# Decay attention in front of two mixing layers: order of the first loads, w_theta split in two pairs, causal mask from a triangle made on the chip

**Profile.** One profiled execution on the slowest core, in us unless ns is written; L12 is line 12 of the kernel. 1 busy time (PEld: TensorE's weight loads), 2 busy tenths in 40 slices (PEclk: granted clock), 3 DMA queues, 4 the chain that ended last, 5 costly groups with the idle time before them and its releaser, 6 DMA issues.

```text
span 378.7 us, 6029 instructions
## 1 busy us (share of the span) xinstructions
PE 367.9 (97%) x2490; PEld 343.7 (91%) x2490; DVE 185.8 (49%) x267; ACT 131.8 (35%) x213; POOL 114.4 (30%) x82
## 2 busy tenths in 40 slices
PE   6699999999999999999999999999999999999996
PEld 4577787878999999999999998898899999999996
DVE  3857885665597243111364551551360238267514
ACT  3156756667573301211141422455227211202100
POOL 4644985613899300000033510129015000000000
PEclk9899999999999999999999999999999999999999
DMA  8945363440244200000002220005000000000314
GB/s 283 392 159 190 115 224 113 166 143 0 85 151 128 85 29 0 0 2 0 2 28 85 84 83 2 0 2 166 28 2 0 2 0 0 3 1 2 130 37 166
DMA packets 15292, 29.21 MB, mean 77 GB/s; under 512 B 1824, under 2 KB 4000, under 8 KB 15264
## 3 DMA queue, kind: packets, MB, share of 16 engines
q1 hardware_dynamic: 14544, 27.92, 21.7%
q10 hardware_dynamic: 720, 0.89, 0.7%
HBM read 25.67 MB, written 3.15 MB: 76 GB/s over the span
## 4 chain that ended last, share of the span: by engine, by line
PE 90%; issue 3%; POOL 2%; DVE 2%; DMA 1%; ACT 1%; ACTq 0%; POOLq 0%
PE bank L442 55%; PE ypair L442 19%; PE bank L417 8%; PE ypair L391 2%; PE bank L350 2%; PE bank L404 1%; PE bank L365 1%; DMA table<-in_tables 1%; PE ypair L381 1%; DVE wtheta_lo L660 1%; POOL ks L813 1%; POOL qs L801 1%; POOL zr L820 0%; DVE am L679 0%; POOL cmask L840 0%
## 5 line engine op out<-in xcount | busy, mean ns | idle before, releaser
L442 PE MATMUL bank<-wtok,ring 128*128 128x384 f32 x432 | 78.6, 334 | 0.0
L442 PEld LDWEIGHTS bank<-wtok,ring 128*128 128x128 f32 x432 | 75.3, 188 | 0.1
L442 PE MATMUL bank<-wsg_hi,ring 128*128 128x384 f32 x144 | 38.3, 334 | 0.0
L826 POOL TENSOR_TENSOR win_lo<-stage,win_hi 128x512 fp32r<-128x512 f32 x8 | 13.2, 1661 | 74.6 <-ACT win_hi L597 74.6
L697 DVE TENSOR_TENSOR ring<-x,ring 128x768 fp32r<-128x768 f32 x16 | 16.7, 1048 | 31.3 <-ACT ring L581 31.3
L581 ACT ACTIVATE ring<-x 128x768 fp32r<-128x768 f32 x16 | 13.5, 846 | 46.3 <-PE bank L442 46.3
L442 PE MATMUL ypair<-wtok,ring 128*128 128x384 f32 x144 | 28.5, 334 | 0.0
L826 POOL TENSOR_TENSOR wtok<-stage,wtok 128x768 fp32r<-128x768 f32 x12 | 25.6, 2162 | 7.5 <-ACT wtok L597 7.5
L697 DVE TENSOR_TENSOR ring<-zi,ring 128x512 fp32r<-128x512 f32 x12 | 16.0, 1355 | 23.0 <-ACT ring L581 23.0
L442 PEld LDWEIGHTS bank<-wsg_hi,ring 128*128 128x128 f32 x144 | 26.1, 188 | 0.0
L442 PEld LDWEIGHTS ypair<-wtok,ring 128*128 128x128 f32 x144 | 25.3, 188 | 0.0
(11 more groups left out here) (108 smaller groups left out, 746.0 us busy)
## 6 DMA issues: line engine op xcount, KB each, us to landing
q_in<-in_qT SPq DMA_DIRECT2D x12, 256.0 KB, 3.8
kT_in<-in_kT SPq DMA_DIRECT2D x12, 256.0 KB, 4.0
outT<-x SPq DMA_DIRECT2D x16, 192.0 KB, 1.9
k_in<-in_k SPq DMA_DIRECT2D x11, 256.0 KB, 4.2
v_in<-in_v SPq DMA_DIRECT2D x11, 256.0 KB, 2.7
stage<-in_w_tok_rT SPq DMA_DIRECT2D x6, 384.0 KB, 4.9
stage<-in_w_tok_iT SPq DMA_DIRECT2D x6, 384.0 KB, 3.2
stage<-in_w_sgT SPq DMA_DIRECT2D x6, 384.0 KB, 2.9
```

What stands on the lines that cost most here:

```text
L442: mm = pe.matmul(banks[n][:, 0:cols], still[a], move[w], start=(k == 0 and j == 0), stop=(k == p.k - 1 and j == 2))
L826: pool.tensor_tensor(lo, stage[:, (n + DT) % STAGE, 0:src.shape[1]], hi, ALU.subtract).then_inc(w_ready, 1)
```

**Old kernel.**

| what | value |
|---|---|
| time before, median of 3 runs | 382.71 us (381.51 to 382.84) |
| profiled execution, its own time | 380.43 us |
| its span | 378.7 us |
| TensorE matmul (PE) busy | 367.9 us, 97% |
| VectorE (DVE) busy | 185.8 us, 49% |
| ScalarE (ACT) busy | 131.8 us, 35% |
| GpSimd (POOL) busy | 114.4 us, 30% |
| mean granted TensorE clock | 0.995 of full speed |

**Reference program.**

```python
# attention
for t in range(S):
    state = gamma[None, :, None, None] * state + np.einsum('bhd,bhe->bhde', k[:, :, t], v[:, :, t])
    y[:, :, t] = scale * np.einsum('bhd,bhde->bhe', q[:, :, t], state)
# first layer, x = y with heads side by side (B, S, 512)
theta = x @ w_theta
zr, zi = x * np.cos(theta), x * np.sin(theta)
u = x + w_tok_r @ zr + w_tok_i @ zi          # per batch
u = u + np.maximum(u @ w_ch, 0.0)
# second layer
h = gelu_tanh(u @ w_in); a, v = halves(h)
v_s = w_sg @ (layer_norm(v) * g_ln) + b_sg   # per batch
out = u + (a * v_s) @ w_out
```

**Change tried.** Chunk 1's four tiles and v of chunk 0 are loaded on the SyncE queue in front of w_theta; the ScalarE queue loads the tables first and no longer v. The copies and splits of w_theta are cut in two pairs: one after the masks of chunk 0, one after those of chunk 1. GpSimd makes a 0/1 triangle before any load has landed, and VectorE multiplies it by the decay to get `cmask`, where before VectorE spread the decay and GpSimd cut the triangle out of it.

```diff
--- before.py
+++ after.py
@@ -124,6 +124,7 @@
         cos = a2.take("cos", [P, 2, D])
         qdec = a2.take("qdec", [P, PAIRS, P])
         cmask = a2.take("cmask", [P, 2, PAIRS, P])
+        causal = a2.take("causal", [P, P])
 
         banks = [ctx.enter_context(nc.psum_tensor(f"bank{n}", [P, BANK], F32)) for n in range(4)]
         ypair = ctx.enter_context(nc.psum_tensor("ypair", [P, 2, BANK], F32))
@@ -140,7 +141,8 @@
 
         qdec_in = sem("qdec_in")
         tables_in = sem("tables_in")
-        cmask_filled = sem("cmask_filled")
+        causal_filled = sem("causal_filled")
+        causal_ready = sem("causal_ready")
         cmask_ready = sem("cmask_ready")
         ident_in = sem("ident_in")
         late_in = sem("late_in")
@@ -313,10 +315,11 @@
                 sp.dma_start(stage[:, slot, 0:src.shape[1]], src).then_inc(stage_in[slot], 16)
 
             load_scores(0)
+            sp.dma_start(v_in[:, 0, :], v[0, 0]).then_inc(v_arrived[0], 16)
+            load_scores(1)
+            load_values(1)
             for n in range(DT):
                 load_weight(n)
-            load_scores(1)
-            load_values(1)
             for i in range(IN_SLOTS, NCH):
                 load_scores(i)
                 load_values(i)
@@ -521,13 +524,12 @@
 
         @block.scalar
         def _(act):
+            act.dma_start(table[:, :], tables).then_inc(tables_in, 16)
             act.dma_start(qdec[:, :, :], q_decay).then_inc(qdec_in, 16)
-            act.dma_start(table[:, :], tables).then_inc(tables_in, 16)
             act.dma_start(k_in[:, 0, :], k[0, 0]).then_inc(k_arrived[0], 16)
-            act.dma_start(v_in[:, 0, :], v[0, 0]).then_inc(v_arrived[0], 16)
             act.dma_start(ident[:, :], identity).then_inc(ident_in, 16)
 
-            for n in range(DT):
+            def round_wtheta(n):
                 act.wait_ge(stage_in[n], 16)
                 act.activation(wtheta_hi[:, n, :], stage[:, n, 0:D], ACT.Copy).then_inc(wtheta_hi_ready, 1)
 
@@ -599,6 +601,9 @@
             for i in range(NCH + 2):
                 if 1 <= i <= NCH:
                     store_x(i - 1)
+                if i < 2:
+                    round_wtheta(2 * i)
+                    round_wtheta(2 * i + 1)
                 if i >= 3:
                     sine(i - 3)
                 if i >= 2:
@@ -648,17 +653,17 @@
             dve.memset(cos[:, 0, 0:WARM_COLS], 0.0).then_inc(warm_zeroed, 1)
 
 
+            dve.wait_ge(causal_ready, 1)
             dve.wait_ge(tables_in, 16)
             for r in range(2):
-                for j in range(2):
-                    decay = mdec[:, 4 * j + 2 * r:4 * j + 2 * r + 2]
-                    dve.tensor_copy(cmask[:, r, 2 * j:2 * j + 2, :], decay.unsqueeze(2).broadcast_to([P, 2, P])).then_inc(cmask_filled, 1)
-
-            def split_wtheta():
-                for n in range(DT):
-                    dve.wait_ge(wtheta_hi_ready, n + 1)
-                    dve.tensor_tensor(wtheta_lo[:, n, :], stage[:, n, 0:D], wtheta_hi[:, n, :],
-                                      ALU.subtract).then_inc(wtheta_ready, 1)
+                decay = mdec[:, r * PAIRS:(r + 1) * PAIRS].unsqueeze(2).broadcast_to([P, PAIRS, P])
+                dve.tensor_tensor(cmask[:, r, :, :], causal[:, :].unsqueeze(1).broadcast_to([P, PAIRS, P]), decay,
+                                  ALU.mult).then_inc(cmask_ready, 1)
+
+            def split_wtheta(n):
+                dve.wait_ge(wtheta_hi_ready, n + 1)
+                dve.tensor_tensor(wtheta_lo[:, n, :], stage[:, n, 0:D], wtheta_hi[:, n, :],
+                                  ALU.subtract).then_inc(wtheta_ready, 1)
 
             def split_x(i):
                 xT = x[:, :, i * P:(i + 1) * P]
@@ -728,8 +733,9 @@
                     mask(i, 1)
                     if i % CHUNKS < CHUNKS - 1:
                         state(i)
-                if i == 0:
-                    split_wtheta()
+                if i < 2:
+                    split_wtheta(2 * i)
+                    split_wtheta(2 * i + 1)
                 if i >= 3:
                     magnitude(i - 3)
                     imaginary(i - 3)
@@ -787,6 +793,10 @@
 
         @block.gpsimd
         def _(pool):
+            pool.memset(causal[:, :], 1.0).then_inc(causal_filled, 1)
+            pool.wait_ge(causal_filled, 1)
+            pool.affine_select(out=causal[:, :], in_=causal[:, :], compare_op=ALU.is_ge, fill=0.0, base=0,
+                               pattern=[[1, P]], channel_multiplier=-1).then_inc(causal_ready, 1)
             pool.memset(minus_half[:, :], -0.5).then_inc(half_ready, 1)
             pool.memset(half_pi[:, :], float(np.pi / 2)).then_inc(half_ready, 1)
 
@@ -835,10 +845,6 @@
                 pool.tensor_tensor(rstd[:, s], veps[:, s], minus_half[:, :], ALU.pow).then_inc(rstd_ready, 1)
 
             scale_q(0)
-            for r in range(2):
-                pool.wait_ge(cmask_filled, 2 * r + 2)
-                pool.affine_select(out=cmask[:, r, :, :], in_=cmask[:, r, :, :], compare_op=ALU.is_ge, fill=0.0, base=0,
-                                   pattern=[[0, PAIRS], [1, P]], channel_multiplier=-1).then_inc(cmask_ready, 1)
             scale_k(0)
             for i in range(NCH + 2):
                 if i + 1 < NCH:
@@ -882,7 +888,8 @@
     slots = np.arange(PAIRS)
     pair_gamma = gamma[4 * (slots[None, :] // 2) + 2 * row_half[:, None] + slots[None, :] % 2]
     q_decay = pair_gamma[:, :, None] ** (t + 1) / np.sqrt(HD)
-    m_decay = gamma[None, :] ** -(t[:, None] + 1.0)
+    by_half = gamma.reshape(2, 2, 2).transpose(1, 0, 2).reshape(H)
+    m_decay = by_half[None, :] ** -(t[:, None] + 1.0)
     k_decay = [gamma[None, :] ** -(P * c + t[:, None] + 1.0) for c in range(C)]
     state_decay = [pair_gamma ** (P * (c + 1.0)) for c in range(C - 1)]
     tables = np.concatenate([m_decay, *k_decay, *state_decay, moe2_g_ln.reshape(D // P, P).T], axis=1)
```

**Outcome.** Run time went down by 0.96%.

The kernel after took 378.38 us, median of 12 executions (376.67 to 381.06), against 382.68 us for the kernel before in the same comparison (380.8 to 383.1): a ratio of 0.9904, 95% interval 0.9874 to 0.9933. It is 4.3 us faster by the medians, 3.7 us by the ratio; 2.4 us were forecast.

A forecast was written before the change was run, and what follows sets the result against it. TensorE, full from about 18 us on, sets the time, so only the wait before 18.01 us can be won: 18.0 - 15.8 = 2.2 us, a little more with cheaper splits, giving 380.3 us, between 378.9 and 381.9 us.

The forecast's parts named there:

- the sum: Outputs of chunk 1 start at 15.8 instead of 18.0 us, so 2.2 us are won, carried to the end.
- that place on VectorE: Masks of chunk 1 stand behind all four w_theta splits, 5.48 us from 10.33 us on; half is moved behind them.
- the mask: Two GpSimd selections that held the first mask until 8.19 us go; perhaps 0.7 us at chunk 0, which does not add.
- a full TensorE carries the gain to the end: TensorE is full from about 18 us on, so the 2.2 us won earlier last to the end.
- half of 5.48 us: On VectorE, ahead of chunk 1's masks: moving the second pair of splits takes 2.7 us out of the way.
- the start of the outputs at 15.8 us: First pair split by 13.5 us, chunk 1's masks end at about 15.8 us, against outputs at 18.0 us before.
- the 2.3 us of the sum: On VectorE: chunk 1's masks, with the split of x between the two, need 2.3 us from 15.73 us on.
- the cheaper splits: On VectorE: a little more gain if the splits run at less cost beside an idler GpSimd; no size given.
- the later landing of w_theta takes a part back: Chunk 1's tiles load first, 2.7 us; w_theta's last slice lands at about 12.5 us, the second at about 11.2 us.
- the scores of chunk 1 are no limit: Scores of chunk 1 do not hold its masks: its q, waited for until 10.56 us, comes earlier.
- The other side: Second pair ends after chunk 2's turn, holding theta and chunk 2's masks: two 2 us waits, not one of 3; 384.9 us.

**Why the prediction was right, and where its size was off.**

The prediction said: the masks of chunk 1 stand behind four splits of w_theta on VectorE; move half of the splits behind them and, with w_theta loaded later, the outputs of chunk 1 start at 15.8 instead of 18.0 us; TensorE, full from there on, carries the gain to the end; 2.2 us by the sum, 380.3 us forecast, between 378.9 and 381.9 us. The direction and the mechanism held; the measured 378.38 us lies 0.5 us under that range, while the ratio 0.9904 times the 382.71 us from which the forecast started gives 379.0 us, at its lower edge. The gain was undersized by 1.3 to 1.9 us.

**The main cause is that place on VectorE.** With all four splits put back in front of the masks of chunk 1, loads and mask as after, the kernel took 380.21 us, a ratio to before of 0.9973 (0.9945 to 1.0002) where the whole change has 0.9904 (0.9874 to 0.9933): most of the gain was gone. With only the load order put back, most of it stayed, ratio 0.9937 (0.9899 to 0.9976). How much of the gain needs no clock was measured with TensorE's early waits filled by small matmuls in both kernels, so that the clock stayed up (a recorded mean of 1.000 in all 14 executions): the whole change then took 377.23 us and the kernel before 380.06 us, 2.8 us apart. The outputs of chunk 1 start at 14.87 instead of 17.65 us there, and behind the outputs of chunk 2 both kernels take 353.8 to 353.9 us to the end. With the load order of before, these outputs started at 15.82 us: by these profiles, one execution each, some 1.8 us come with the pairs and the mask and 0.9 us with the loads.

**Right: a full TensorE carries the gain to the end.** No later wait took back any of it; the tail kept its length to 0.1 us in every kernel profiled.

**Mis-sized: the cost of the splits, "half of 5.48 us", and the start of the outputs at 15.8 us.** The sum took 1.37 us for each split, the mean of before. But the four of before were not alike: the first took 0.68 us, before GpSimd started to scale q and k of chunks 1 and 2, the other three 1.53 to 1.76 us beside it. In the kernel after the two left in front took 0.69 us each (1.38 us for the pair). With chunk 1 loaded first, GpSimd is done with it by about 10.2 us, and its next load comes at 13.2 us: the pair falls into this gap. All four splits in one piece took only 2.73 us there, beside a GpSimd busy for 0.60 of 2.70 us. The load order is not the only way to this price: with the loads of before the pair took 1.28 us too, because it was started before GpSimd's scaling. The prediction had named the cheaper splits in its last clause, without a number. The masks and the split of x between them took 1.9 us at a full clock, not the 2.3 us of the sum. Together: the outputs of chunk 1 start at 14.87 us there, not at 15.8 us. The Trainium skill, page "SBUF — State Buffer", section "Who interferes with whom", says that a VectorE instruction with both inputs in SBUF contends with a GpSimd instruction that reads SBUF; its section "Summary: rules for kernel authors" adds that the second one to issue fully blocks until the first finishes. The trace agrees: in the kernel before the second split is recorded from 10.93 us on, while GpSimd's scaling of q runs until 12.13 us, and ends at 12.68 us, 1.75 us for work that takes 0.69 us alone. Where the split came no later than the scaling (both at 10.48 us, with the loads of before put back), it kept its 0.68 us and the scaling took 1.80 instead of 1.27 us.

**Right: the later landing of w_theta takes a part back.** The last slice was expected at about 12.5 us and the second at about 11.2 us. In the profile of the kernel after, the two first roundings ran from 10.46 to 11.77 us and the first pair was split at 12.50 us, where 13.5 us was forecast. At a full clock the pair started 1.57 us later than the four of before (11.54 against 9.97 us).

**Missing from the sum: TensorE's clock.** The prediction treated the first 18 us as waits only. In fact TensorE runs parts of them at its 1.2 GHz level instead of 2.4 GHz. In the profiled execution of the kernel after this broke another step, that the scores of chunk 1 are no limit: they ran from 12.11 to 14.03 us, 1.92 instead of 1.16 us, and the first mask waited 1.58 us for them. The split of x behind it then fell beside GpSimd's scaling of k and took 1.44 instead of 0.68 us. Outputs and scores from 16.88 us on then lost 1.6 us more. In all, the outputs of chunk 2 start at 25.35 us in this execution and at 21.75 us with the waits filled, 3.6 us apart; for the kernel before it is 24.87 against 24.53 us. That is why its profile showed no gain. The typical execution of before loses some too: with its waits filled, and nothing else changed, it went from 381.45 to 380.06 us.

What the clock adds to the gain is open. The measured gain of 3.7 to 4.3 us less the 2.8 us of the filled kernels leaves 0.9 to 1.5 us. But filling took 1.4 us off the kernel before and 1.15 us off the kernel after (378.38 to 377.23 us, in different comparisons), which leaves only 0.2 us; the two reckonings differ because the kernel before took 382.68 us in the one comparison and 381.4 us in the others. The granted clock sorts the executions only in part: those of the kernel before at 0.999 to 1.000 took 379.0 to 379.1 us (three of 35), those at 0.987 took 382.6 to 382.9 us, but of the six of 12 of the kernel after at 1.000 two took 378.96 and 379.43 us, and the record also reads 1.00 while matmuls run at half speed near the start. Whether the change itself moves the clock is not shown either. In the two profiles with chunk 1 loaded first and nothing filled, the scores of chunk 0 took 2.08 us each; in the two with w_theta loaded first 1.16 and 1.63 us, one execution of each.

**The other side did not come.** The feared case was a second pair so late that theta and the masks of chunk 2 would wait, at 384.9 us. (Two waits of 2 us instead of one of 3 us are 1 us more than 382.71 us, so 383.7 us; the sum does not give 384.9 us.) The pair ended at 18.27 us in the kernel after, theta began at 22.39 us; at a full clock 17.25 us against 18.79 us. The margin is there, but it shrank; the masks of chunk 2 started right behind the pair, at 17.18 us, and TensorE did not wait for them.

**Open: the mask.** The 0/1 triangle was not run alone. Its trace shows `cmask` ready at 5.29 us, 3.5 us ahead of the scores that it is multiplied with, while before the first mask waited 0.74 us for GpSimd's selection. But q was scaled later, from 5.27 instead of 4.64 us at a full clock, and so the scores came later: the first mask started at 7.87 us after and at 7.86 us before. No direct gain is visible; whether the triangle helps otherwise is not shown.

**What to carry to other kernels.**

When one engine's queue holds back a full TensorE, sort that queue by who needs the result first, and look at what the neighbour engine does in the same microseconds: a split in a pause of GpSimd cost less than half of one started behind GpSimd's work (0.69 against 1.53 to 1.76 us). Price work in a wait-ridden stretch by its duration there and not by a mean over other company, and before comparing two profiles see from equal matmuls whether both ran at the same clock; here two single profiles hid a gain of about 4 us.

**What was not expected of the hardware.**

- The granted clock reads 1.00 from the start of a trace until its first record, which stands at 13.7 us in the kernel after. There the scores of chunk 0 took 2.08 us at a reading of 1.00; with the waits filled the same 16 instructions took 1.16 us. The Trainium skill, page "TensorE: Matmul & The Clock Gate", section "Seeing it yourself", warns that the records of clock changes have been seen to be unreliable; this trace agrees, by 2.08 against 1.16 us.
- Executions of one kernel spread over about 4 us (379.0 to 382.95 us for the kernel before, 376.67 to 381.06 us for the kernel after), with a mean granted clock from 0.987 to 1.000. With small matmuls in TensorE's early waits the spread was about 1 us (376.54 to 377.49 us in 4 executions, 379.11 to 380.13 us in 10).
- A 128x512 tensor_tensor of VectorE from SBUF took 0.69 us beside an idle GpSimd and up to 1.76 us beside a busy one. Which of the two loses goes by who starts first: the second split of w_theta took 1.75 us behind GpSimd's scaling of q and 0.68 us where it started together with it.
